# Attention, a gated feed-forward layer and eight experts in one kernel: reordered blocks in the first and the last tile

**Trace summary.** The page is one execution under the profiler, slowest core; times in us unless marked ns, Lnnn a source line. Parts: engine busy times, 40 slices in busy tenths (PEclk is TensorE's granted clock), DMA queues, the critical chain, the costliest instruction groups (busy, mean ns, idle before and its releaser), DMA issues.

```text
span 638.8 us, 11148 instructions
## 1 busy us (share of the span) xinstructions
PE 611.8 (96%) x3935; PEld 470.0 (74%) x3935; DVE 411.5 (64%) x912; ACT 328.6 (51%) x713; POOL 265.3 (42%) x375
## 2 busy tenths in 40 slices
PE   7799989999999999999999999999999999999994
PEld 5466765875766766766766757757589999999994
DVE  5999999899898997998998998902011111011110
ACT  4777877766767766767756757653110110111100
POOL 1866875464365464553654555542310110011101
PEclk9899999999999999999999999999999999999998
DMA  9999800000000000000000000000696776766501
GB/s 239 214 360 337 244 14 0 16 20 2 17 18 1 18 18 2 16 18 2 18 18 2 1 18 2 9 9 1 211 384 185 263 270 208 279 216 235 174 2 39
DMA packets 55182, 65.45 MB, mean 102 GB/s; under 512 B 32282, under 2 KB 32282, under 8 KB 55132
## 3 DMA queue, kind: packets, MB, share of 16 engines
q1 hardware_dynamic: 53388, 60.05, 29.5%
q0 software_dynamic: 1744, 4.76, 2.0%
HBM read 52.89 MB, written 12.30 MB: 102 GB/s over the span
## 4 chain that ended last, share of the span: by engine, by line
PE 91%; ACT 3%; POOL 2%; issue 1%; DMA 1%; SPq 1%; DVE 0%; POOLq 0%; ACTq 0%
PE ps L574 14%; PE ps L869 12%; PE ps L855 11%; PE ps L526 7%; PE ps L533 7%; PE ps L527 7%; PE ps L507 7%; PE ps L480 6%; PE ps L491 6%; PE ps L465 4%; PE ps L589 2%; DMA w_loads<-in_moe_w_gate 1%; PE ps L702 1%; PE ps L880 1%; ACT pt L928 1%
## 5 line engine op out<-in xcount | busy, mean ns | idle before, releaser
L1563 POOL TENSOR_TENSOR s_ring<-s_ring,z_pair 128x576 f32<-128x576 f32 x72 | 100.7, 1420 | 68.9 <-ACT z_pair L1063 68.9
L1374 DVE MATCH_REPLACE8 w_top<-m,w_top 128x576 f32<-128x576 f32 x144 | 105.7, 741 | 0.0
L1368 DVE MAX8 m<-w_top 128x8 f32<-128x576 f32 x144 | 101.5, 745 | 0.0
L574 PE MATMUL ps<-wo_space,hid 128*128 128x512 f32 x216 | 100.7, 593 | 0.8 <-issue 0.8
L526 PE MATMUL ps<-w_parts,x_hi 128*128 128x512 f32 x196 | 81.7, 417 | 0.0
L527 PE MATMUL ps<-w_parts,x_hi 128*128 128x512 f32 x196 | 77.5, 395 | 0.0
L869 PE MATMUL ps<-arena,w_loads 128*128 128x168 f32 x512 | 75.8, 307 | 0.6 <-issue 0.6
L1588 POOL DMA_INDIRECT out_rows<-arena,s_ring x16 | 15.1, 941 | 147.0 <-DVE arena L1398 144.5
L855 PE MATMUL ps<-arena,w_loads 128*128 128x168 f32 x512 | 74.3, 306 | 0.6 <-ACT arena L928 0.6
L855 PEld LDWEIGHTS ps<-arena,w_loads 128*128 128x128 f32 x512 | 73.3, 190 | 0.9 <-ACT arena L928 0.9
L869 PEld LDWEIGHTS ps<-arena,w_loads 128*128 128x128 f32 x512 | 73.2, 190 | 0.8 <-issue 0.8
(11 more groups left out here) (143 smaller groups left out, 877.8 us busy)
## 6 DMA issues: line engine op xcount, KB each, us to landing
w_loads<-in_moe_w SPq DMA_DIRECT2D x16, 2048.0 KB, 8.9
dispatched_rows<-drow SPq DMA_DIRECT2D x18, 260.0 KB, 7.1
w_loads<-in_moe_w_gate SPq DMA_DIRECT2D x3, 1024.0 KB, 7.7
w_loads<-in_moe_w_val SPq DMA_DIRECT2D x3, 1024.0 KB, 9.9
wo_space<-in_moe_w_out SPq DMA_DIRECT2D x1, 3072.0 KB, 11.5
arena<-dispatched_rows SPq DMA_DIRECT2D x8, 341.2 KB
out_rows<-drow SPq DMA_DIRECT2D x9, 256.0 KB, 5.2
q_space<-in_q SPq DMA_DIRECT2D x8, 256.0 KB, 3.3
```

Source lines behind the costliest of these rows:

```text
L574: last = mm(blk[0], hid[:, c * P:(c + 1) * P], wo_s[:, c, :], start=(c == 0), stop=(c == CF - 1))
L1368: vec.max(m8[:, 2 * (n % 2) + a, i, :], w_top[:, a, :]).then_inc(s["top_step"], 1)
L1374: vec.match_replace(w_top[:, a, :], m8[:, 2 * (n % 2) + a, i, :], w_top[:, a, :], NEG).then_inc(s["top_step"], 1)
L1563: gp.tensor_tensor(row, row, z_pair[:, a, :], ALU.subtract).then_inc(s["lowered"], 1)
```

**Timings so far.**

| | before |
|---|---|
| time, median of 3 runs | 640.18 us (639.88 to 641.45) |
| profiled execution | 640.57 us, its span 638.8 us |
| TensorE matmul busy | 611.8 us (96%) |
| TensorE weight load busy | 470.0 us (74%) |
| VectorE busy | 411.5 us (64%) |
| ScalarE busy | 328.6 us (51%) |
| GpSimd busy | 265.3 us (42%) |
| chain that ended last | PE 91%, ACT 3%, POOL 2%, issue 1%, DMA 1% |
| granted TensorE clock, mean | 0.991 |

**Computes.**

```python
# 1. attention, 2 batches x 8 heads x 576 tokens x 64, only the 32 largest scores of a row count
scores = scale * q @ k.T
kth = np.partition(scores, -32, axis=-1)[..., -32:-31]
scores = np.where(scores >= kth, scores, -1e9)
attn = softmax(scores)                       # exp(s - max) / (sum + 1e-9)
x = (attn @ v)                               # -> [1152, 512]
# 2. gated feed-forward, 512 -> 1536 -> 512
xn = x / sqrt(mean(x * x) + 1e-6) * rms_g
g, val = xn @ w_gate, xn @ w_val
x = (g * sigmoid(g) * val) @ w_out
# 3. top-1 experts: 8 experts, capacity 288, 512 -> 1024 -> 512
idx = argmax(x @ r_gate); gate = softmax(x @ r_gate)[idx]
# token i takes the next free place of its expert
h = relu(disp[e] @ w1[e]); y = h @ w2[e]
out[i] = gate[i] * y[idx[i], place[i]]
```

**Modification.** In the first tile (tile 0), pieces 9 and 10 of the high weight parts and piece 10 of the low parts are computed at other places; the transposes of probabilities stand ahead of value blocks and the ends of those blocks ahead of the values; VectorE computes the low part of x and silu before its searches; ScalarE scales value block 0 in another place. In the last tile the output is gathered in another PSUM bank; in the slot of its last head pair the output product stands around the transposes; the transposes of tile 7's output stand inside a gate block. In expert 0 the two halves of the turned rows are signalled apart, and TensorE waits for later chunks of x and h only at the matmul that reads them.

```diff
-        6: (2, GAMMA), 7: (3, GAMMA), 8: (5, ALPHA), 9: (5, GAMMA), 10: (6, GAMMA), 11: (7, MARKS)}
+        6: (2, GAMMA), 7: (3, GAMMA), 8: (5, ALPHA), 9: (6, MARKS), 10: (6, MARKS), 11: (7, MARKS)}
...
-       6: (3, ALPHA), 7: (4, ALPHA), 8: (5, ALPHA), 9: (6, GAMMA), 10: (7, ALPHA), 11: (7, ALPHA)}
+       6: (3, ALPHA), 7: (4, ALPHA), 8: (5, ALPHA), 9: (6, GAMMA), 10: (6, GAMMA), 11: (7, ALPHA)}
...
+        def out_bank(t):
+            return blk[0] if t < NT - 1 else pt_ps
...  TensorE, ffn_out
-                    last = mm(blk[0], hid[...], wo_s[:, c, :], ...)
+                    last = mm(out_bank(t), hid[...], wo_s[:, c, :], ...)
...  TensorE, chosen_rows
+                    if c == 1:
+                        last.then_inc(s["xt_half"], 1)
                 last.then_inc(s["xt_done"], 1)
...  TensorE, dense, ahead of the first output product of a tile
-                            pe.wait_ge(s["val_copied"], t * 3 + 3)
+                            if t < NT - 1:
+                                pe.wait_ge(s["val_copied"], t * 3 + 3)
+                            else:
+                                pe.wait_ge(s["pt_copied"], 3 * NG)
...  TensorE, slots with XB
+                    elif t > 0:
+                        gate_high(t, 0)
+                        turn_out(n)
+                        gate_low(t, 0)
                     else:
                         dense(n, BETA)
-                        if t == 0:
-                            first_block((wv_hi, wv_lo), 0, blk[0])
                         if probs:
                             turn_probs(g, 0)
                         if t == 0:
-                            first_block_end((wv_hi, wv_lo), 0, blk[0])
-                    if not (t > 0 and probs):
+                            first_block((wv_hi, wv_lo), 0, blk[0])
+                    if t == 0:
                         turn_out(n)
                     if probs:
                         turn_probs(g, 1)
                         turn_rest(g)
...
+                    if t == 0:
+                        first_block_end((wv_hi, wv_lo), 0, blk[0])
                     dense(n, GAMMA)
...  TensorE, other slots
                     if early:
                         first_block((wg_hi, wg_lo), early, blk[1])
+                        first_block_end((wg_hi, wg_lo), early, blk[1])
+                    last_pair = due(n, BETA, HID[2]) if n == NG else None
+                    if last_pair is not None:
+                        ffn_out(last_pair, 1)
                     if probs:
                         turn_probs(g, 0)
+                    if last_pair is not None:
+                        turn_hidden(last_pair, 2)
+                        ffn_out(last_pair, 2)
                     if early:
-                        first_block_end((wg_hi, wg_lo), early, blk[1])
                         first_block((wv_hi, wv_lo), early, blk[0])
...
-                    if early == 1:
-                        first_block_end((wv_hi, wv_lo), 1, blk[0])
+                    if early:
+                        first_block_end((wv_hi, wv_lo), early, blk[0])
...
                     values(g)
-                    if n == FIRST + 1:
-                        first_block_end((wv_hi, wv_lo), 2, blk[0])
...  TensorE, hidden of expert 0: the wait for xt_vec moves
+                            if first and f == 0 and c == 2:
+                                pe.wait_ge(s["xt_vec"], e + 2)
...  TensorE, outputs of expert 0: the waits for the last h_act and h_vec move
+                            if first and d == 0 and f in (4, 6):
+                                pe.wait_ge(s["h_act"] if f == 4 else s["h_vec"], e * 2 + 3)
...  ScalarE, slot with XB, tile 0
                         columns(t, range(HP - 1))
+                        marks(g, 0)
                         columns(t, (HP - 1,))
                         squares(t)
-                        marks(g, 0)
                         marks(g, 1)
...  ScalarE, behind dense(n, GAMMA) of that slot (and no longer in slot FIRST)
+                    if t == 0:
+                        value_block(0, 0)
...  ScalarE, slot FIRST: turned_probs(g, 0) stands ahead of score_rows(n + 1, 1), q_columns behind turned_probs(g, 2)
...  ScalarE, slots(0, 0)
+                    act.wait_ge(s["xt_half"], 1)
...  VectorE
                 low_part(n - 1)
                 done = n * 12
+                if FIRST <= n <= FIRST + 2:
+                    beside(n - 1, GAMMA)
...
-                    if a == 0:
+                    if a == 0 and not FIRST <= n <= FIRST + 2:
                         beside(n - 1, GAMMA)
+                low_part(n, True)
                 for i in (1, 2):
                     for a in range(2):
...
                         vec.max(m8[:, 2 * (n % 2) + a, i, :], w_top[:, a, :]).then_inc(s["top_step"], 1)
-                    if i == 1:
-                        low_part(n, True)
```

More of the change, by code:

```diff
@@ L217, in build @@
             "first_spots chosen out_full out_copied picked ranked_set lneg_set spot_base lexp_set gate_step row_ready seen_set dispatched last_dispatched most_set "
-            "meta_in xs_in0 xs_in1 w1_a w1_b w2_a w2_b xt_done xt_act xt_vec h_done h_act h_vec "
+            "meta_in xs_in0 xs_in1 w1_a w1_b w2_a w2_b xt_half xt_done xt_act xt_vec h_done h_act h_vec "
             "yt_done yt_act yt_vec y_done y_act y_vec stored00 stored01 stored10 stored11 "
@@ L573, in ffn_out @@
                         pe.wait_ge(s["t_free"], use[f"h{c // 4}", t] + 1)
-                    last = mm(blk[0], hid[:, c * P:(c + 1) * P], wo_s[:, c, :], start=(c == 0), stop=(c == CF - 1))
+                    last = mm(out_bank(t), hid[:, c * P:(c + 1) * P], wo_s[:, c, :], start=(c == 0), stop=(c == CF - 1))
                 if i == len(OUT) - 1:
@@ L798, in _ @@
                         gate_high(around, 1)
-                    elif not early:
+                    elif not early and last_pair is None:
                         dense(n, BETA)
@@ L806, in _ @@
                         gate_low(around, 1)
-                    if early == 1:
-                        first_block_end((wv_hi, wv_lo), 1, blk[0])
+                    if early:
+                        first_block_end((wv_hi, wv_lo), early, blk[0])
                     t = due(n, GAMMA, OUT[2][0])
-                    if t is not None:
+                    if t is not None and last_pair is None:
                         ffn_out(t, 2)
@@ L846, in hidden @@
             def hidden(e, par):
+                first = isinstance(e, int) and e == 0
                 pe.wait_ge(s["xt_act"], e + 2)
-                pe.wait_ge(s["xt_vec"], e + 2)
+                if not first:
+                    pe.wait_ge(s["xt_vec"], e + 2)
                 pe.wait_ge(w1_in[par], (e - par) * 8 + 16)
@@ L859, in outputs @@
             def outputs(e, par, ahead=True):
-                pe.wait_ge(s["h_act"], e * 2 + 3)
-                pe.wait_ge(s["h_vec"], e * 2 + 3)
+                first = isinstance(e, int) and e == 0
+                pe.wait_ge(s["h_act"], e * 2 + (2 if first else 3))
+                pe.wait_ge(s["h_vec"], e * 2 + (2 if first else 3))
                 pe.wait_ge(w2_in[par], (e - par) * 8 + 16)
@@ L979, in dense @@
                     t = due(n, at, V[i])
-                    if t is not None:
+                    if t is not None and t + i > 0:
                         value_block(t, i)
@@ L1012, in out_rows @@
                         act.wait_ge(s["dispatched"], t * 16)
-                    copy(row_of(t)[:, 0:DM], blk[0]).then_inc(s["out_copied"], 1)
+                    copy(row_of(t)[:, 0:DM], out_bank(t)).then_inc(s["out_copied"], 1)
             def out_turned(n):
@@ L1183, in _ @@
                     around = here and (n == FIRST + 1 or due(n, BETA, G[1]) is not None)
-                    if n == FIRST + 1:
+                    if n in (FIRST, FIRST + 1):
                         turned_probs(g, 0)
@@ L1187, in _ @@
                         score_rows(n + 1, 1)
-                    if around and n != FIRST + 1:
+                    if around and n > FIRST + 1:
                         turned_probs(g, 0)
-                    if next_tile(n) is not None:
+                    if next_tile(n) is not None and n > FIRST:
                         q_columns(next_tile(n))
@@ L1194, in _ @@
                         turned_probs(g, 2)
+                    if n == FIRST:
+                        q_columns(next_tile(n))
                     if here and not around:
@@ L1211, in slots @@
             def slots(e, par):
-                act.wait_ge(s["xt_done"], e + 1)
+                if isinstance(e, int) and e == 0:
+                    act.wait_ge(s["xt_half"], 1)
+                else:
+                    act.wait_ge(s["xt_done"], e + 1)
                 copy(xT[par][:, 0:2, :], ps[:, 0, 0:2 * MAIN].rearrange("p (c n) -> p c n", c=2)).then_inc(s["xt_act"], 1)
```

**Estimate beforehand.** TensorE, busy for 96% of the span, was taken to bound the kernel. 640.2 - 1.7 (start) - 2.7 (end) = 635.8 us, with a few tenths lost to VectorE: 636.3 us, between 634.8 and 638.6.

**Effect.** The edit saved 0.63% of the run time.

| | before | after |
|---|---|---|
| time, median of 5 runs each | 640.18 us (639.63 to 641.47) | 636.14 us (635.77 to 637.29) |
| ratio, 95% interval | | 0.9937 (0.9925 to 0.995) |
| profiled execution, its span | 640.57 us, 638.8 us | 635.77 us, 634.0 us |
| granted TensorE clock, mean | 0.991 | 0.992 |

The account below looks back on a forecast made before the run.

Parts of the forecast that it names:

- TensorE bounds the kernel: Whole kernel: TensorE is busy for 96% of the span, so a wait removed should come off the end one for one.
- The end: Last head pair, logits, output product and expert 0's two products: waits of 0.4, 0.8, 0.4, 0.6, 0.6 us go; together 2.7 us.
- The first wait: At the transposes of the last head pair: a TensorE wait of 0.4 us goes nearly whole.
- Slot 7, at 90 us: First tile: moved block end fills a 0.7 us wait, output product's 0.4 us wait goes, moved matmuls regain 0.2 us.
- Slot 6, at 83 us: First tile: ScalarE splits no weight piece ahead of the copy releasing the scores; about half of a 0.8 us wait goes.
- Slot 5, at 65 us: First tile: transposes stand 1.9 us sooner, but about 1.0 us of new wait for the exponential pays; nothing gained.
- VectorE's earlier waits: Before 100 us: low parts ahead of searches wait some 1.5 us for the high parts; a few tenths lost.
- the strongest way to slower: VectorE's delays at low parts and silu add up; TensorE waits 4 to 5 us more, about 642.5 us; slower: chance 0.04.

**Why the prediction was right, and where its terms were off.**

The main cause of the measured 4.0 us (640.18 to 636.14 us) is the end of the kernel: with only the last tile's and expert 0's changes it took 637.09 us, 2.75 us below the median of before beside it (2.4 us by the ratio), and in the traces the stretch from the last scores to the end is 3.2 us shorter. With only the first tile's changes it took 638.42 us, 1.4 us less (1.0 us by the ratio).

Below, slot n is the stretch from the start of the scores of head pair n + 1 to the start of the next ones.

**TensorE bounds the kernel, so waits taken away at the end pass one for one.** This held. From the last scores to the end, the stretch was 241.0 us in the traces of the kernels with the old end, and 237.7 to 237.8 us in all those with the new one. With the last tile's changes alone, 1.87 us of it arrived at expert 0's first product.

**The end, forecast at 2.7 us from waits of 0.4, 0.8, 0.4, 0.6 and 0.6 us.** Right in mechanism, too small by 0.4 to 0.5 us against the trace: the lead grew by 0.34, 0.91, 0.64, 0.63 and 0.59 us. The first wait was misread: the transposes of the last head pair waited 0.28 us before and no longer wait; the wait of 0.46 us at the pair ahead of it stands in both kernels.

```profile
420.04 0.66 PE L491 MATMUL ps<-ident,s_ring 128*128 128x128 f32 x4 [0.28 <-ACT s_ring L1073]
```

What was left out lies beside the waits: a group of matmuls that follows another without a wait begins before the record of the other ends (the profile models these ends). The logits' record is as long in both kernels, before and after:

```profile
436.09 1.03 PE L702 MATMUL ps<-wr,hid 128*128 128x8 f32 x8 [0.78 <-ACT hid L928]
```

```profile
433.27 1.03 PE L711 MATMUL ps<-wr,hid 128*128 128x8 f32 x8
```

but after the change its first 0.16 us lie beside the product ahead. The 12 matmuls of the output product likewise begin 0.17 us before their transposes' record ends, and take 5.32 us instead of 5.39. So removing these two waits (0.78 and 0.39 us) gave 0.91 and 0.64 us; the two in expert 0 (0.65 and 0.64 us) gave 0.63 and 0.59.

**Slot 7, at 90 us, forecast: a wait of 0.7 us for the transposed probabilities and one of 0.4 us of the output product go, and 0.2 us are regained.** Right. It got 1.47 us shorter (13.84 to 12.37). Before, the values and the output product wait:

```profile
90.76 1.31 PE L507 MATMUL ps<-pt,arena 128*64 128x128 f32 x20 [0.74 <-ACT pt L928]
...
94.03 2.81 PE L574 MATMUL ps<-wo_space,hid 128*128 128x512 f32 x6 [0.39 <-issue]
```

and after, with the end of the value block ahead of them, they do not:

```profile
90.29 1.31 PE L511 MATMUL ps<-pt,arena 128*64 128x128 f32 x20
...
92.03 2.74 PE L578 MATMUL ps<-wo_space,hid 128*128 128x512 f32 x6
```

The slot was as short in the kernel with nothing but this block end and the weight pieces moved, which took 638.96 us, against 640.02 us of the kernel before beside it.

**Slot 6, at 83 us, forecast: half of a wait of 0.8 us goes.** The wait of the scores that end the slot fell from 0.85 to 0.60 us, but the slot did not get shorter: 10.91 us before, 11.26 to 11.28 us after where the query rows are in time. In it the turn of the hidden rows now waits about 0.4 us for ScalarE's copy of the query columns, which stands behind the copies of the transposed probabilities:

```profile
79.86 0.63 PE L469 MATMUL ps<-ident,hid 128*128 128x128 f32 x4 [0.38 <-ACT q_cols L988]
```

This is the term that the prediction counted with the wrong sign: it took the wait that went and did not look at what the rest of the change puts on ScalarE in the same slot. The copy's new place is not shown to be the only reason: with just the block end and the weight pieces moved, and ScalarE's order otherwise as before, the slot takes 11.27 us too, there with a wait of 0.38 us for an exponential behind four weight copies in a row.

**Slot 5, at 65 us, forecast: nothing gained, about 1.0 us of new wait for the exponential pays for what is filled.** The new wait is there, with 0.73 us:

```profile
64.62 0.66 PE L495 MATMUL ps<-ident,s_ring 128*128 128x128 f32 x4 [0.73 <-ACT s_ring L1097]
```

The slot got 0.23 us shorter against the profile of before. But that profile flatters the old order. Four other kernels with the low part of x behind VectorE's first searches all show TensorE waiting 0.7 to 0.9 us for it, and the three of them that also have the old order on TensorE take 11.64 to 11.74 us for the slot. The profile of before lacks this wait, most likely since its clock had stood at 1.2 GHz longer: that held TensorE up by 1.4 to 1.8 us, and VectorE, which began the low part at 62.98 us instead of 62.23 to 62.55, by less. Against these three the slot is 0.9 to 1.0 us shorter (10.75 us). The order on TensorE and ScalarE brings 0.6 to 0.7 us of it (11.00 us with VectorE's old order), the sooner low part the other 0.25 us. So a term put at nothing is worth up to 1.0 us.

**VectorE's earlier waits: "some 1.5 us" at the high parts, a few tenths lost in the end.** The wait at the high parts was 0.54 us in the changed kernel's profile and 1.40 us in the one whose clock stood at 1.2 GHz longer. The loss was real and where it was looked for, VectorE's lag reaching a later slot: in tile 1 the low part comes 0.5 us late for the turned output, and slot 9 takes 11.29 instead of 10.68 us.

```profile
111.88 0.63 PE L469 MATMUL ps<-ident,drow 128*128 128x128 f32 x4 [0.49 <-DVE x_lo L1328]
```

With VectorE's old order this wait goes and slot 9 is back at 10.67 us, but an exponential comes 0.73 us late in slot 8, behind the later silu. Over slots 5 to 9 the new order is 0.4 us ahead, so the strongest way to slower, VectorE's delays adding up to 4 to 5 us in slots 6 to 9, did not come near.

**The sum.** Forecast 1.7 us less some tenths, about 1.2, at the start and 2.7 at the end, together 3.9; measured 1.0 to 1.4 and 2.4 to 2.75 us in separate kernels, 4.0 us together. Both halves fit within what the times can tell, but the forecast came within 0.2 us of the measured time by luck: at the start the term of slot 6 had the wrong sign and that of slot 5 stood at nothing, and the two errors nearly cancelled.

**What stays open.** The two parts' gains sum to 4.2 us by the medians and 3.3 us by the ratios, and the interval of the whole is 3.2 to 4.8 us; nothing finer than half a microsecond is settled by times here. The gain of the first tile also depends on how long the clock stood at 1.2 GHz: over slots 5 to 9 the new order takes 58.63 us in a profile with either length, the old one 59.36 us with the longer and 60.09 to 60.14 us with the shorter, so it is 0.7 or 1.5 us in the traces, on top of the end's 3.2 us. Why the clock stood longer in some executions is open. In the profiled execution of the changed kernel TensorE waited 0.7 us for tile 2's query rows, which landed 13.6 us after their issue; with them loaded ahead of the output weights they landed after 6.4 us and the wait was not there, but the time was no better (636.17 us), and two kernels with the new first tile and the old load order had no such wait either.

**What to carry to other kernels.**

Where one engine is busy for 96% of the span, list its waits and fill each with independent work that is already there: the five at the end gave their length to within 0.05 us, or up to 0.25 us more. Near the start, where a second engine (here VectorE) has almost no idle time, sum up per slot what a reordering fills and what it delays: one block end and the weight pieces moved for it shortened their slot by 1.47 us, but cost 0.36 us in the slot before. Compare two traces from a matmul that both reach before the first changed instruction, not from zero; here that takes out 1.5 us, a third of the difference of the spans. Even from there a single trace of before can flatter the old order, as it did by 0.7 us in slot 5, so set several kernels that share the order beside each other.

**What the runs showed of the hardware.**

The time for which TensorE's clock stays at 1.2 GHz after its idle stretch at 20 to 28 us varies between executions of the same instructions: it began between 26.7 and 27.9 us, and ended at 33.6 and 34.0 us in the profile of before and in the one with the query rows loaded first, and between 30.2 and 31.3 us in the other six. It moves all that follows by about 1.5 us, though part of that is given back: the kernel with the old first tile and the new end came 1.76 us sooner to the scores of pair 6 than the kernel before, and took 0.76 us longer from there to the next scores. The Trainium skill, page "TensorE: Matmul & The Clock Gate", section "Part 1: The HAM clock gate (the "warmup" mystery)", has a hardware block set the clock by how busy the array has been recently; these traces agree in that, in the kernel before, the half rate follows a stretch in which TensorE was busy for 3.75 of 8 us, and the clock is back at 2.4 GHz after one with no gap (5.00 of 5 us from 28 to 33 us).

A second thing: a wait for a DMA can stand in one profile and not in another of the same load order. The same 256 KB of query rows, issued right behind 3 MB of weights, landed after 12.1 to 12.5 us in six profiles, without a wait, and after 13.6 us in one, where TensorE waited 0.7 us. So one profile does not give its price.
